# Attention and two expert layers in one kernel: order of the first stage's loads and splits, and order of the routing gap

## What was changed

In the first stage the weight loads 0 and 1 are issued after all four token tiles have landed; their lo halves are made by VectorE instead of GpSimd; the warm-up products are 8 instead of 12 and 42 instead of 60. In the routing gap the counts are taken from three products each instead of one, 44 warm-up products stand in place of 26, the gate is worked out after the slot rows, expert 0 is loaded without a condition ahead of it, w1's quarters are column halves, so that the first half product needs one quarter, and the gates are gathered after the four first gathers of rows. VectorE's order after the gate is now: quarter 0, x of tile 0, quarter 1, first part of the tables (`tiled`), quarter 2, x of tile 1, quarter 3, h of tile 0, second part of the tables (`tabled`).

```diff
-WARM_FIRST, WARM_STATES, WARM_TOKENS, WARM_SCORE = 5, 12, 2, 60
+WARM_FIRST, WARM_STATES, WARM_TOKENS, WARM_SCORE = 5, 8, 2, 42
...
@@ sync
+            def load_expert(k):
+                e = sp.value_load(plan_i[0:1, 0, k:k + 1], min_val=0, max_val=NE - 1)
+                for q in range(NQ):
...
+                    if q < 2:
+                        src = w1_v[bass.ds(e, 1), :, :, q * 512:(q + 1) * 512].rearrange("e p c f -> p (e c) f")
+                        dst = we_raw[:, q, :].rearrange("p (c f) -> p c f", c=CD)
...
+            load_expert(0)
             used = sp.value_load(plan_i[0:1, 2, 0:1], min_val=1, max_val=NE)
-            for k in range(NE):
+            for k in range(1, NE):
                 with sp.If(used > k):
...
+                    load_expert(k)
@@ gpsimd
-            load_weights(0)
...
-            load_weights(1)
-            pool.wait_ge(whi_done, 1)
-            nc.gpsimd.tensor_tensor(win_lo[:, :, 0:2 * P], stage[:, 0:1024].rearrange("p (c f) -> p c f", c=CD),
-                                    win_hi[:, :, 0:2 * P].bitcast(F32), ALU.subtract).then_inc(wlo_done, 1)
-            load_weights(2)
-            pool.wait_ge(whi_done, 2)
-            nc.gpsimd.tensor_tensor(wout_lo[:, 0:2, :], stage[:, 1024:2048].rearrange("p (f d) -> p f d", f=2),
-                                    wout_hi[:, 0:2, :].bitcast(F32), ALU.subtract).then_inc(wlo_done, 1)
-            for k in range(3, CHUNKS):
+            for t in range(TT):
+                pool.wait_ge(ld_first[t], 16)
+            for k in range(2):
+                load_weights(k)
+            for k in range(2, CHUNKS):
                 load_weights(k)
...
                 gather(t, t)
-                if t == 1:
-                    pool.wait_ge(gates_stored, 16 * (B + 2))
-                    carry_wait(1)
-                    for i in range(2):
-                        gather_gate(i)
+            pool.wait_ge(gates_stored, 16 * (B + 2))
+            carry_wait(1)
+            for i in range(2):
+                gather_gate(i)
@@ tensor
-            pe.wait_ge(shift_ready, 1)
-            nc.tensor.matmul(PS[:, 0, 0:NE], upper[:, :], run_blk[:, 2, :], start=True, stop=True)
-            nc.tensor.matmul(PS[:, 1, 0:NE], ones[:, :], run_blk[:, 2, :], start=True, stop=True
-                             ).then_inc(count_mm, 1)
-            keep_warm(26, 3)
+            pe.wait_ge(hot_ready, 1)
+            for bank, left in ((0, upper), (1, ones)):
+                for n, right in enumerate((run_blk[:, 0, :], hot_blk[:, 0, :], hot_blk[:, 1, :])):
+                    last = nc.tensor.matmul(PS[:, bank, 0:NE], left[:, :], right, start=(n == 0), stop=(n == 2))
+            last.then_inc(count_mm, 1)
+            keep_warm(44, 3)
...
             def expert_hidden(t, i, k):
-                pe.wait_ge(we_lo_done, k * NQ + 2)
...
                 for n in range(2):
+                    pe.wait_ge(we_lo_done, k * NQ + n + 1)
...
-                        at = c * FF2 + n * 512
+                        at = (n * CD + c) * 512
...
-            pe.wait_ge(tabled, 1)
+            pe.wait_ge(tiled, 1)
             expert_tile(0, 0)
@@ scalar
             def expert_tile(t, i):
-                copy_h(t)
                 if isinstance(t, int) and t == 0:
                     split_next(0, W1_QUARTERS)
+                else:
+                    copy_h(t)
                 split_next(t, W2_QUARTERS)
                 split_next(t + 1, W1_QUARTERS)
                 copy_x(t + 2, i)
...
-            act.wait_ge(shift_ready, 2)
+            act.wait_ge(shift_ready, 1)
...
             relu(0)
             copy_x(1, 1)
+            copy_h(0)
             act.wait_ge(tabled, 1)
@@ vector
...
+                if tiles < TT:
+                    nc.vector.tensor_copy(junk_1[:, :], hot_blk[:, tiles - 1, 0:1]).then_inc(hot_ready, 1)
                 for t in range(tiles):
                     seq.link(nc.vector.tensor_tensor(run_blk[:, t + 1, :], run_blk[:, t, :], hot_blk[:, t, :],
                                                      ALU.add))
-                if tiles < TT:
-                    nc.vector.tensor_reduce(junk_1[:, :], run_blk[:, tiles, :], AX, ALU.add).then_inc(shift_ready, 1)
...
             back(0, 1)
+            split_weights(0)
             t_lo(0, S)
+            split_weights(1)
...
-            dve.wait_ge(root_done, 2)
-            r.link(V.tensor_scalar(norm[:, :], norm[:, :], 1e-6, None, ALU.add))
-            r.add(V.reciprocal(norm[:, :], norm[:, :]))
-            r.link(V.tensor_tensor(te3(rb[:, :]), te3(logits[:, :]), over_e(best[:, :]), ALU.subtract))
-            V.tensor_tensor(te3(rb[:, :]), te3(rb[:, :]), over_e(norm[:, :]), ALU.mult).then_inc(shift_ready, 1)
...
-            V.reciprocal(gate[:, :], gate[:, :]).then_inc(gate_ready, 1)
             dve.wait_ge(perm_mm, NT)
...
             V.tensor_copy(dst_i[:, :], slot_f[:, 2, :]).then_inc(routed, 1)
 
+            dve.wait_ge(root_done, 2)
+            r.link(V.tensor_scalar(norm[:, :], norm[:, :], 1e-6, None, ALU.add))
+            r.add(V.reciprocal(norm[:, :], norm[:, :]))
+            r.link(V.tensor_tensor(te3(rb[:, :]), te3(logits[:, :]), over_e(best[:, :]), ALU.subtract))
+            V.tensor_tensor(te3(rb[:, :]), te3(rb[:, :]), over_e(norm[:, :]), ALU.mult).then_inc(shift_ready, 1)
...
+            V.reciprocal(gate[:, :], gate[:, :]).then_inc(gate_ready, 1)
...
+            dve.wait_ge(gather_seq, 2)
+            split_expert(0, 0)
+            copy_x(0, 0)
+            split_expert(1, 0)
 
             r.link(V.tensor_tensor(
                 te[:, :, :], iota_b[:, 0:TAB].rearrange("p (t e) -> p t e", e=1).broadcast_to([P, TAB, NE]),
...
-            r.add(V.tensor_copy(tile_n[:, :], ends[:, NE - 1:NE]))
-            dve.wait_ge(gather_seq, 2)
-            for q in W1_QUARTERS:
-                split_expert(q, 0)
-            copy_x(0, 0)
+            V.tensor_copy(tile_n[:, :], ends[:, NE - 1:NE]).then_inc(tiled, 1)
+            split_expert(2, 0)
+            copy_x(1, 1)
+            split_expert(3, 0)
+            copy_h(0)
...
             V.tensor_copy(due_i[:, :, :], due_f[:, :, :]).then_inc(tabled, 1)
-            copy_x(1, 1)
-            for q in range(2, NQ):
-                split_expert(q, 0)
             dve.wait_ge(tabled, 1)
             expert_tile(0, 0)
```

More of the change, by code:

```diff
@@ L233, in bass_attention_two_moe @@
         route_seq, gate_exp, count_mm, perm_mm = sem("route_seq"), sem("gate_exp"), sem("count_mm"), sem("perm_mm")
-        shift_ready, selb_ready = sem("shift_ready"), sem("selb_ready")
+        shift_ready, selb_ready, hot_ready, tiled = sem("shift_ready"), sem("selb_ready"), sem("hot_ready"), sem("tiled")
         posb_ready = sem("posb_ready")
@@ L337, in _ @@
                 sp.wait_ge(y_stored[t], Y_STORED[t])
+            def load_expert(k):
+                e = sp.value_load(plan_i[0:1, 0, k:k + 1], min_val=0, max_val=NE - 1)
+                for q in range(NQ):
+                    n = k * NQ + q
+                    if k:
+                        sp.wait_ge(we_lo_done, n - NQ + 1)
+                    if q < 2:
+                        src = w1_v[bass.ds(e, 1), :, :, q * 512:(q + 1) * 512].rearrange("e p c f -> p (e c) f")
+                        dst = we_raw[:, q, :].rearrange("p (c f) -> p c f", c=CD)
+                    else:
+                        c = 4 * (q - 2)
+                        src = w2_v[bass.ds(e, 1), :, c:c + 4, :].rearrange("e p c d -> p (e c) d")
+                        dst = we_raw[:, q, :].rearrange("p (c d) -> p c d", c=4)
+                    sp.dma_start(dst, src).then_inc(ld_we[q], 16)
+            load_expert(0)
             used = sp.value_load(plan_i[0:1, 2, 0:1], min_val=1, max_val=NE)
-            for k in range(NE):
+            for k in range(1, NE):
                 with sp.If(used > k):
[L341 to L353, removed]
+                    load_expert(k)
         @block.gpsimd
@@ L1023, in split_weights @@
                 dve.wait_ge(whi_done, k + 1)
-                if k == 2:
-                    dve.wait_ge(wlo_done, 2)
                 if k % 2 == 0:
@@ L1347, in _ @@
                                 ALU.is_equal).then_inc(selb_ready, 1)
+            dve.wait_ge(perm_mm, NT)
+            r.link(V.tensor_copy(slot_f[:, 0, :], PS[:, 2, 0:TAB]))
+            r.link(V.tensor_scalar(slot_f[:, 1, :], slot_f[:, 0, :], 0.0, -1.0, ALU.is_gt, ALU.mult))
+            r.link(V.scalar_tensor_tensor(out=slot_f[:, 1, :], in0=slot_f[:, 0, :], scalar=float(NTOK // 2),
+                                          in1=slot_f[:, 1, :], op0=ALU.add, op1=ALU.add))
+            r.add(V.tensor_copy(src_i[:, :], slot_f[:, 1, :]))
+            r.link(V.tensor_scalar(slot_f[:, 2, :], slot_f[:, 0, :], 0.0, float(2 * NTOK), ALU.is_equal, ALU.mult))
+            r.link(V.tensor_tensor(slot_f[:, 2, :], slot_f[:, 1, :], slot_f[:, 2, :], ALU.add))
+            V.tensor_copy(dst_i[:, :], slot_f[:, 2, :]).then_inc(routed, 1)
```

## The program it belongs to

```python
def reference(x, state, w_in, w_out, expert_emb, tau, w1, w2):
    # x (8, 8, 512, 64), state (8, 8, 32, 64)
    s = x @ state.T / 8;  a = softmax(s);    xread = a @ state     # tokens read states
    s2 = state @ x.T / 8; a2 = softmax(s2);  sread = a2 @ x        # states read tokens
    x = concat([xread, sread], axis=2)        # -> 4608 rows of 512
    y = relu(x @ w_in) ** 2 @ w_out           # 512 -> 2048 -> 512
    logits = norm(y) @ norm(expert_emb).T / tau                    # 8 experts
    e = argmax(logits);  gate = softmax(logits)[e]
    for each expert k:                        # 512 -> 1024 -> 512
        out[e == k] = gate * (relu(y[e == k] @ w1[k]) @ w2[k])
    return out
```

## The kernel as it stood

| | before |
|---|---|
| median of 3 runs, us | 1343.01 |
| the profiled execution, us | 1343.12 |
| its span, us | 1341.1 |
| TensorE busy, share of the span | 98% |
| VectorE busy | 47% |
| ScalarE busy | 39% |
| GpSimd busy | 16% |
| mean granted TensorE clock | 0.992 |

### Its profile

How to read it: one execution, slowest core, us unless ns; L and a number is a source line. 1 busy time by engine, 2 the same in 40 slices (tenths; PEclk the granted TensorE clock), 3 DMA queues, 4 the chain that set the end, 5 groups by cost and what they waited for, 6 DMA issues and landing times.

```text
span 1341.1 us, 23660 instructions
## 1 busy us (share of the span) xinstructions
PE 1315.7 (98%) x6967; PEld 1088.7 (81%) x6968; DVE 629.8 (47%) x1332; ACT 527.8 (39%) x831; POOL 211.7 (16%) x320
## 2 busy tenths in 40 slices
PE   8999999999999999999999998799999999999997
PEld 7878788787887888888878888788888888888886
DVE  5366554554654654545543457842221273223521
ACT  2564535435435435345343352332222353223421
POOL 3110000000000000000000001433322353332532
PEclk9999999999999999999999998899999999999999
DMA  3632010100100100100000000652111182212311
GB/s 99 183 100 68 20 19 34 33 0 33 33 0 33 33 0 33 33 31 2 16 32 0 1 32 20 223 191 79 42 42 41 47 307 102 78 47 96 101 41 33
DMA packets 68931, 79.17 MB, mean 59 GB/s; under 512 B 45056, under 2 KB 46112, under 8 KB 68896
## 3 DMA queue, kind: packets, MB, share of 16 engines
q1 hardware_dynamic: 51600, 40.89, 10.5%
q0 software_dynamic: 9984, 28.34, 6.5%
q10 hardware_dynamic: 7312, 9.49, 2.1%
HBM read 60.33 MB, written 19.42 MB: 59 GB/s over the span
## 4 chain that ended last, share of the span: by engine, by line
PE 94%; DVE 2%; issue 1%; ACT 1%; DMA 1%; ACTq 0%; DVEq 0%; POOL 0%; POOLq 0%
PE PS L631 28%; PE PS L615 27%; PE PS L722 15%; PE PS L748 15%; PE PS L733 2%; PE PS L704 1%; PE PS L493 1%; PE PS L521 1%; DMA x_tok<-in_x_dram 1%; PE PS L563 1%; PE PS L550 1%; PE PS L531 1%; PE PS L691 1%; PE PS L539 1%; DVE we_lo L1375 0%
## 5 line engine op out<-in xcount | busy, mean ns | idle before, releaser
L1148 DVE TENSOR_TENSOR g_lo<-relu_g,g_hi 128x512 fp32r<-128x512 f32 (+1 forms) x144 | 95.4, 662 | 338.6 <-ACT g_hi L876 338.5
L863 ACT ACTIVATE relu_g<-PS 128x512 f32<-128x512 f32 (+1 forms) x144 | 82.7, 574 | 397.0 <-PE PS L615 384.3
L615 PE MATMUL PS<-xt_hi,win_hi 128*128 128x512 f32 (+1 forms) x576 | 217.9, 378 | 1.6 <-DVE xt_lo L1103 1.6
L631 PE MATMUL PS<-wout_hi,g_hi 128*128 128x512 f32 x544 | 217.0, 399 | 1.9 <-DVE g_lo L1148 1.9
L615 PE MATMUL PS<-xt_hi,win_lo 128*128 128x512 f32 (+1 forms) x576 | 217.4, 377 | 0.0
L615 PE MATMUL PS<-xt_lo,win_hi 128*128 128x512 f32 (+1 forms) x576 | 217.3, 377 | 0.0
L631 PE MATMUL PS<-wout_lo,g_hi 128*128 128x512 f32 x544 | 212.2, 390 | 0.0
L631 PE MATMUL PS<-wout_hi,g_lo 128*128 128x512 f32 x544 | 212.0, 390 | 0.0
L1156 DVE CUSTOM_DVE_ANT_0 junk<-y_sb,emb 128x512 bf16<-128x512 f32 x256 | 176.2, 688 | 8.1 <-DVE logit_blk L1156 2.9
L631 PEld LDWEIGHTS PS<-wout_hi,g_hi 128*128 128x128 f32 x544 | 102.2, 188 | 35.1 <-issue 12.1
L615 PEld LDWEIGHTS PS<-xt_hi,win_hi 128*128 128x128 f32 x576 | 108.3, 188 | 23.4 <-issue 2.4
(11 more groups left out here) (215 smaller groups left out, 1723.6 us busy)
## 6 DMA issues: line engine op xcount, KB each, us to landing
we_raw<-in_moe_w_dram SPq DMA_DIRECT2D x28, 1024.0 KB, 5.5
moe_rows<-y_sb ACTq DMA_DIRECT2D x32, 256.0 KB, 2.3
x_tok<-in_x_dram SPq DMA_DIRECT2D x30, 256.0 KB, 4.3
y_sb<-in_moe_w_in_dram POOLq DMA_DIRECT2D x8, 512.0 KB, 3.9
y_sb<-in_moe_w_out_dram POOLq DMA_DIRECT2D x8, 512.0 KB, 4.2
emb<-in_moe_expert_emb_dram SPq DMA_DIRECT2D x4, 512.0 KB, 4.8
x_g<-moe_rows,gather_idx POOLq DMA_INDIRECT x42, 3.5
gate_g<-gates,gather_idx POOLq DMA_INDIRECT x40, 2.3
```

What stands on the lines that cost most here:

```text
L615: last = nc.tensor.matmul(PS[:, f % 2, 0:n], w[:, c, f * P:(f + 1) * P], v[:, c, 0:n], start=(m == 0), stop=(m == 3 * CD - 1))
L631: last = nc.tensor.matmul(PS[:, YB + t, :], v[:, f % 2, t * P:(t + 1) * P], w[:, f, :], start=(f == 0 and m == 0), stop=(f == CF1 - 1 and ...
L863: nc.scalar.activation(relu_t[:, 0:n], PS[:, f % 2, 0:n], ACT.Relu).then_inc(relu_done, 1)
L1148: nc.vector.tensor_tensor(g_lo[:, f % 2, 0:n], g_full[:, 0:n], g_hi[:, f % 2, 0:n].bitcast(F32), ALU.subtract).then_inc(glo_done, 1)
```

## Timing with the edit

Change in run time: +0.61%.

The changed kernel takes 1350.81 us (median of 4 runs, 1350.42 to 1352.19), the kernel before 1342.88 us beside it: a ratio of 1.0061, 95% interval 1.0048 to 1.0073. It is 7.9 us slower. The forecast was slower too, 1346.0 us with a range up to 1350; the direction holds, the size lies just outside the range. The profiled execution took 1350.48 us with a span of 1348.7 us, 7.6 more than before.

A forecast was written before the change was run, and what follows sets the result against it. TensorE was taken as busy nearly throughout, so only its waits at the first stage and routing gap count: 1343.0 - 5.5 - 0.5 + 7 + 2 = 1346.0 us, range 1339 to 1350.

The forecast's parts named there:

- first stage: Start of the kernel: last token tile some 2.5 us earlier, VectorE done about 3 us earlier; sum -5.5 us.
- routing gap: Between the last choice of expert and the first expert product: that product starts 0.5 us earlier on balance.
- the step that failed: At the first expert product: -0.5 us, after gains from a warm clock and losses to longer counts and the gate.
- The mechanism: After the first expert product: late tables delay ScalarE's splits, x of tile 2 and relu of tile 1, to near 886 us.
- the slot products: Before the slot rows: kept warm, these products run as fast as the selections come, some 3 us sooner.
- the longer count: Counts from three products each, ahead of the slot rows: takes about 1 us back.
- The wait and the clock: Before tile 2's first product: TensorE waits 7 us for ScalarE, then the fallen clock costs about 2 us more.

## Looking back

### Why the prediction had the direction right and the size wrong

**The main cause of the slowdown is VectorE's new order: the second part of the tables stands behind all four quarters of the first expert's weights and h of tile 0.** With the old order alone put back into the changed kernel it took 1339.8 us instead of 1350.81; with the new order alone put into the kernel before that took 1355.76 us instead of 1342.82. In both kernels with the new order TensorE waits 7.5 us in one piece, ahead of the transposes of tile 1's hidden rows, and the wait is gone when the order is undone. The forecast was 3.0 us slower, measured were 7.9; the step that failed is the gain that it counted on ahead of the first expert product.

The mechanism was forecast as it happened, as far as ScalarE goes. The tables say in which tile a quarter of the next expert is split, so ScalarE can't begin these splits without them, and its copy of x for tile 2 and its relu for tile 1 stand behind the splits in its program. In the changed kernel the tables ended at 873.5 us, the relu 9.7 us later at 883.2 us; TensorE had been done since 875.8. Before, ScalarE began the same work at 868.9 us and ended it at 877.6, just ahead of TensorE's need at 878.95. Of the 9.7 us 5.4 are arithmetic (two splits of 1.9 us, a copy of 0.6 and a relu of 1.0); in the rest ScalarE's queue reads table entries and takes branches (the second split's row shows 2.80 us of idling that ended in issue alone).

What the prediction left out is VectorE. Behind the tables it makes the lo halves of the same two quarters, with table reads and branches between them, and then that of x of tile 2, done at 885.9 us; TensorE waited another 0.67 us for it, and the chain that ended last runs here and not over the relu. Before the change this was the path without slack: TensorE waited 0.28 us for x of tile 2 at 880.26 us. With 30 products of the identity added on TensorE in the long wait, the transposes behind it were faster (1.09 us instead of 1.97), the wait for x grew to 1.52 us, and the first product of tile 2 still began 30.8 us behind the first expert product, against 30.9. So by these rows an earlier relu alone would not have brought that product forward; no run tried that edit.

**The first stage: right.** Forecast -5.5 us (2.5 for the tokens, 3 for VectorE), measured -5.3 in the trace (first product of block 0 at 24.49 instead of 29.79 us). Token tiles landed 2.7 us sooner once no weights were loaded beside them, and from there to the first score product, which needs VectorE's work, it took 2.6 us less: the two operations that had run beside GpSimd's subtractions were short again (a 128x16 addition 2.32 us, 0.17 without them; a 128x512 subtraction 1.40 us, 0.69 without). No run undid the later loads or the move of the subtractions by itself. The Trainium skill's "GPSIMD Engine Reference", section 1 (Specifications), says that GpSimd shares its interfaces to SBUF with VectorE and that VectorE instructions with two SBUF inputs contend with it; this case's trace agrees for that addition, 2.32 against 0.17 us.

**The first expert product: the step that failed.** The prediction had it 0.5 us earlier on account of the routing gap (3 us won at the slot products, 1 lost to the longer count, most of the rest lost to the gate); the gap cost 2.0 us instead (5.1 us ahead at the last choice of expert, 3.1 ahead at the first expert product). The three-product counts took 1.2 us more (VectorE got them 3.04 instead of 1.82 us after the choice), near the 1 us that was forecast. From there to the end of the slot products 1.6 us were won, where 3 were forecast: the 34 products took 5.78 us instead of 7.42, since the granted clock was only 0.74 in that stretch of the changed kernel. And from the slot rows to the first expert product it took 11.8 us instead of 9.4. The prediction had seen the gate move behind the slot rows and the ten stores ahead of ScalarE's copy, but not TensorE's own queue: the transpose of the gate and 18 warm-up products stand ahead of the transposes of x, so TensorE sat at the gate until 848.67 us and then ran 5.4 us of warm-up before it looked at the gathered rows. With the gate worked out ahead of the slot rows again, and nothing else undone, the first expert product came 3.75 us earlier and the kernel took 1347.8 us, 3.0 less. Some 0.9 us of the 3.75 belong to the clock: another run with the same program up to that point as the changed kernel, whose slot products took 4.41 us, had its first expert product at 855.23 us instead of 856.16. So a part of this miss, about 0.9 us, is that of one execution's clock.

**The wait and the clock: mis-sized by a little.** Forecast 7 us of waiting and 2 for the clock; by the chain that ended last, the stretch from the first expert product to the first product of tile 2 grew from 21.65 to 30.87 us, that is by 9.2, and that product by another 1.0 (6.48 for 5.46 us). The 9.2 hold the wait of 7.50 us, a second one of 0.67 for x of tile 2, and transposes that took 1.97 and 1.11 us at a granted clock of 0.50. The rest of the program, 455 us of tiles, is 0.5 us longer in the profile; what that is stays open.

By the profile: -5.1 + 2.0 + 9.2 + 1.0 + 0.5 = +7.6 us, which is what the span shows; the times show 7.9. The prediction's -5.5 - 0.5 + 7 + 2 = +3.0 missed by 2.5 us at the first expert product, by 1.2 at wait and clock, and by 0.4 and 0.5 us at the first stage and in the tiles. All four misses go the same way, so none of them hid another.

**The new halves of w1: needed with the new order only.** They let the first expert product start with one quarter split instead of two. In the changed kernel that product waited 0.3 us for x, not for the weights; with the new order alone in the kernel before, which has the old halves, it waited 2.5 us for the second quarter. With the old order put back, where both quarters are split ahead of x, it waited the same 0.3 us, and again for x. That the halves cost nothing was not tested by a run of its own.

### What to carry to other kernels

When work that looks like bookkeeping is moved behind work that feeds the next product, ask for each table which engine reads it first and what stands behind that read in that engine's program: here ScalarE's relu of the next tile stood behind splits that needed the table. Find the chains whose slack is smallest in the old trace before adding to them (here VectorE's x of tile 2, on which TensorE already waited 0.28 us, and ScalarE's relu of tile 1, with 1.3 us between 877.6 and 878.95). And follow every engine's queue in order: a wait on a side result (the gate) holds up all that is queued behind it, warm-up products included.

### What the runs showed of the hardware that was not expected

The granted clock differed between executions at places where the program is the same. The 34 slot products took 5.78 us at a mean clock of 0.74 (838.5 to 844.4 us) in the changed kernel, and 4.41 us in the kernel with the gate ahead of the slot rows again and in the one with 30 more products of the identity behind them, both at 0.99 or above. In the profiled execution of the kernel with the old order, TensorE ran at 0.50 from 25 to 27 us and its first product of block 0 took 4.58 us, where the changed kernel, with the same first stage, had 1.00 and 3.00 us. In both, TensorE had just had two short pauses, of some 0.5 us around 21.5 and some 1.5 us around 23.7 us; what decides between the two clocks in an execution no run shows. Windows of the kernel with the old order (stretch, its length; busy time and number of instructions of TensorE, its weight loads, VectorE, ScalarE and GpSimd; granted clock, DMA share, GB/s):

```profile
23.00:25.00 2.00, 0.60 (x2) 0.56 (x3) 1.43 (x3) 2.00 (x4) 0.78 (x1) 0.94 0.15 33
25.00:27.00 2.00, 2.00 (x6) 1.55 (x5) 2.00 (x3) 0.00 (x1) 0.00 (x0) 0.50 0.57 229
```

and of the changed kernel:

```profile
23.00:25.00 2.00, 0.51 (x2) 0.48 (x3) 1.35 (x3) 1.98 (x4) 0.78 (x1) 1.00 0.21 47
25.00:27.00 2.00, 2.00 (x10) 1.64 (x9) 2.00 (x3) 0.09 (x1) 0.00 (x0) 1.00 0.56 215
```

Six products instead of ten in the same 2 us are the price of a granted clock of 0.50 (1.2 GHz) instead of 1.00 (2.4 GHz). So differences of 1.4 to 1.6 us between two single profiles of this kernel can be the clock's. Filling the wait of 7.5 us with products of the identity held the clock at 1.00 there, but did not keep it up behind: after two short waits (0.82 and 1.52 us) it was 0.54 from 885 to 887 us, and the first product of tile 2 took 6.71 us. The Trainium skill's "TensorE: Matmul & The Clock Gate", section "What's actually happening", says that the throttled state is the default and activity releases it; the trace of the changed kernel agrees, with 0.50 in the idle stretch from 879 to 881 us, 0.81 from 888.5 to 890 us and 1.00 from 890 to 892 us, once products ran again.
